# A token table without gates, and first products by terms

### Which function is being tuned?

```python
state = gamma * state + einsum('bhd,bhe->bhde', k[:, :, t], v[:, :, t])   # 4 batches, 8 heads, 768 steps, dim 64
y[:, :, t] = scale * einsum('bhd,bhde->bhe', q[:, :, t], state)
x = y laid out as 3072 tokens x 512
h = x @ w_in                                   # 512 x 2048
P = a[0] + a[1]*h + a[2]*h**2 + a[3]*h**3
Q = 1 + |b[0]|*|h| + |b[1]|*h**2
x = (P / (Q + 1e-6)) @ w_out                   # 2048 x 512
logits = x @ w_gate + modality_bias[modality_id]
e_idx = argmax(logits, axis=1)                 # 8 experts
gate_w = softmax(logits)[e_idx]
for e in range(8):                             # w1: 512 x 1024, w2: 1024 x 512
    out[mask_e] = gate_w[mask_e] * (relu(x[mask_e] @ w1[e]) @ w2[e])
```

### What was edited?

In the opening, `mm1` of the first two hidden tiles is replaced by `mm1_first_two`: six matmuls of constants, then both high x high terms, both terms with `x1_lo`, and both with `win_lo`. The wait for the last state moves behind the first three hidden tiles. VectorE splits the activations first and then three pieces of `win_lo`; GpSimd splits one piece instead of two.

In the routing, VectorE chooses the experts of the first 20 tiles before the last four tiles' logits are there. The payload holds the token number alone; `slot_token` is written right after its sum and signals `tokens_ready`, on which GpSimd gathers. The gates are laid and summed in two halves by matmuls of their own, one half ahead of the first transposes of rows and one behind them. The tables of the blocks are written last. `keep_busy` after the sum has five matmuls instead of six, and two matmuls of constants stand ahead of the last group's transposes.

At the end, SyncE waits for the output's transfers block by block, in place of GpSimd's waits on counted values.

```diff
-                if opening and f % (FT // 2) == 0:
-                    pe.wait_ge(win_hi_done, WCH // 2 if f == 0 else WCH)
-                fs = slice(f * P, (f + 1) * P)
+                if opening and f == FT // 2:
+                    pe.wait_ge(win_hi_done, WCH)
                 for n, (wt, xt) in enumerate(((win_hi, x1_hi), (win_lo, x1_hi), (win_hi, x1_lo))):
-                    if n == 1 and opening and f == 0:
-                        pe.wait_ge(win_lo_pool, 2)
-                        pe.wait_ge(win_lo_dve, 2)
                     if n == 1 and opening and f == FT // 2:
-                        pe.wait_ge(win_lo_dve, WCH - 2)
+                        pe.wait_ge(win_lo_dve, WCH - 1)
                     if n == 2 and f == 0:
                         pe.wait_ge(x1_lo_ready, opened(at(g, GC, GC)))
-                    for kk in range(KT):
-                        t = nc.tensor.matmul(bank_h[f % 2][:], wt[:, kk, fs], xt[:, kk, :],
-                                             start=(n == 0 and kk == 0), stop=(n == 2 and kk == KT - 1))
+                    t = mm1_term(f, n, wt, xt)
                 t.then_inc(h_ready, 1)
+
+            def mm1_term(f, n, wt, xt):
+                for kk in range(KT):
+                    t = nc.tensor.matmul(bank_h[f % 2][:], wt[:, kk, f * P:(f + 1) * P], xt[:, kk, :],
+                                         start=(n == 0 and kk == 0), stop=(n == 2 and kk == KT - 1))
+                return t
+
+            def mm1_first_two():
+
+                pe.wait_ge(win_hi_done, WCH // 2)
+                pe.wait_ge(x1_hi_ready, opened(GC))
+                for f in range(2):
+                    mm1_term(f, 0, win_hi, x1_hi)
+                pe.wait_ge(x1_lo_ready, opened(GC))
+                for f in range(2):
+                    mm1_term(f, 1, win_hi, x1_lo)
+                pe.wait_ge(win_lo_pool, 1)
+                pe.wait_ge(win_lo_dve, WCH // 2 - 1)
+                for f in range(2):
+                    mm1_term(f, 2, win_lo, x1_hi).then_inc(h_ready, 1)
...
+            for _ in range(6):
+                nc.tensor.matmul(bank_a[1][:, 0:P], C("causal"), C("causal"), start=True, stop=True)
+            mm1_first_two()
+            for f in range(2, LAG):
+                mm1(0, f)
             pe.wait_ge(x1_copied, opened(GC))
             pe.wait_ge(state_ready, opened(GC))
-            for f in range(LAG):
-                mm1(0, f)
...
+            for _ in range(2):
+                nc.tensor.matmul(bank_last[GC - 1][:, 0:2 * P], ident, cst[:, 0:2 * P], start=True, stop=True)
...
-                m = nc.tensor.matmul(banks[2][:, 0:3 * 32], r_in_slot[:, t, :],
-                                     r_payload[:, t].rearrange("p a b -> p (a b)"),
-                                     start=(t == 0), stop=(t == TILES - 1))
+                m = nc.tensor.matmul(banks[2][:, 0:32], r_in_slot[:, t, :], r_payload[:, t], start=(t == 0), stop=(t == TILES - 1))
             m.then_inc(slots_summed, 1)
-            keep_busy(6)
+            keep_busy(5)
+
+            def sum_gates(half):
+                pe.wait_ge(gates_laid, half + 1)
+                for t in range(half * TILES // 2, (half + 1) * TILES // 2):
+                    m = nc.tensor.matmul(banks[1][:, 64:128], r_in_slot[:, t, :], r_gates[:, t].rearrange("p a b -> p (a b)"),
+                                         start=(t == 0), stop=(t == TILES - 1))
+                if half == 1:
+                    m.then_inc(gates_summed, 1)
+
+            sum_gates(0)
...
+            transpose_rows(0, 0, 1)
+            sum_gates(1)
             pe.wait_ge(table_ready, 1)
-            transpose_rows(0, 0, 1)
...
+            act.wait_ge(gates_ready, 1)
...
-            for i in range(2):
-                split_win_low(pool, i, win_lo_pool)
+            split_win_low(pool, 0, win_lo_pool)
...
-            pool.wait_ge(table_ready, 1)
-            pool.wait_ge(x2_stored, opened(16 * TILES))
+            pool.wait_ge(tokens_ready, 1)
...
+            pool.wait_ge(table_ready, 1)
...
-            counts = [pool.value_load(halves[0:1, n:n + 1], min_val=TILES // 2, max_val=16) for n in range(4)]
-            for s, count in zip((*e_out, *rows_in), counts):
-                pool.wait_ge(s, 16 * count)
-            pool.sem_inc(all_stored, 1)
...
-            split_win_low(dve, 2, win_lo_dve)
-            split_win_low(dve, 3, win_lo_dve)
             split_x1(0)
+            for i in range(1, WCH // 2):
+                split_win_low(dve, i, win_lo_dve)
...
+            def choose(ts):
+
+                n = ts.stop - ts.start
+
+                def per_tile(a):
+                    return a[:, ts].unsqueeze(2).to_broadcast([P, n, E])
+
+                done(nc.vector.tensor_reduce(r_max[:, ts], logits[:, ts], AX_X, ALU.max))
+                done(nc.vector.tensor_tensor(r_key[:, ts], logits[:, ts], per_tile(r_max), ALU.is_equal))
+                done(nc.vector.scalar_tensor_tensor(r_key[:, ts], r_key[:, ts], -float(E),
+                                                    C("expert").unsqueeze(1).to_broadcast([P, n, E]), ALU.mult, ALU.add))
+                done(nc.vector.tensor_reduce(r_min[:, ts], r_key[:, ts], AX_X, ALU.min))
+                done(nc.vector.tensor_tensor(r_onehot[:, :, ts].rearrange("p e t -> p t e"), r_key[:, ts], per_tile(r_min),
+                                             ALU.is_equal))
+
+            dve.wait_ge(mm2_done, opened(at(GROUPS - 1, FT, 8)))
+            dve.wait_ge(logit_copied, opened(TILES - GC))
+            choose(slice(0, TILES - GC))
+            step(nc.vector.memset(r_expert[:], 0.0))
+            for c in range(GC):
+                copy_logits(GROUPS - 1, c)
             dve.wait_ge(logit_copied, opened(TILES))
-            done(nc.vector.tensor_reduce(r_max[:], logits[:], AX_X, ALU.max))
-            nc.vector.tensor_tensor(r_shift[:], logits[:], per_tile(r_max[:]), ALU.subtract).then_inc(shifted_ready, 1)
-
-            done(nc.vector.tensor_tensor(r_key[:], logits[:], per_tile(r_max[:]), ALU.is_equal))
-            done(nc.vector.scalar_tensor_tensor(r_key[:], r_key[:], -float(E), per_expert(C("expert")),
-                                                ALU.mult, ALU.add))
-            done(nc.vector.tensor_reduce(r_min[:], r_key[:], AX_X, ALU.min))
-            done(nc.vector.tensor_tensor(r_onehot[:].rearrange("p e t -> p t e"), r_key[:], per_tile(r_min[:]),
-                                         ALU.is_equal))
+            choose(slice(TILES - GC, TILES))
...
+            nc.vector.tensor_tensor(r_shift[:], logits[:], r_max[:].unsqueeze(2).to_broadcast([P, TILES, E]), ALU.subtract)\
+                .then_inc(shifted_ready, 1)
...
-            done(nc.vector.reciprocal(r_gate[:], r_gate[:]))
-            done(nc.vector.tensor_copy(r_gate_hi[:], r_gate[:]))
-            step(nc.vector.tensor_copy(r_values[:, :, 1], r_gate_hi[:].bitcast(F32)))
-            step(nc.vector.tensor_tensor(r_values[:, :, 2], r_gate[:], r_gate_hi[:].bitcast(F32), ALU.subtract))
+            dve.wait_ge(logit_copied, opened(TILES))
             done(nc.vector.tensor_tensor(r_in_block[:], C("iota32").unsqueeze(1).to_broadcast([P, TILES, 32]),
                                          r_slot_f[:, 1].unsqueeze(2).to_broadcast([P, TILES, 32]), ALU.is_equal))
             for i in range(TILES // SUM_TILES):
                 ts = slice(i * SUM_TILES, (i + 1) * SUM_TILES)
-                done(nc.vector.tensor_tensor(r_in_slot[:, ts],
+                step(nc.vector.tensor_tensor(r_in_slot[:, ts],
                                              C("iota128").unsqueeze(1).to_broadcast([P, SUM_TILES, P]),
                                              r_slot_f[:, 0, ts].unsqueeze(2).to_broadcast([P, SUM_TILES, P]),
                                              ALU.is_equal))
-                nc.vector.tensor_tensor(r_payload[:, ts],
-                                        r_in_block[:, ts].unsqueeze(2).to_broadcast([P, SUM_TILES, 3, 32]),
-                                        r_values[:, ts].unsqueeze(3).to_broadcast([P, SUM_TILES, 3, 32]),
+                nc.vector.tensor_tensor(r_payload[:, ts], r_in_block[:, ts],
+                                        C("tokenid")[:, ts].unsqueeze(2).to_broadcast([P, SUM_TILES, 32]),
                                         ALU.mult).then_inc(payload_ready, 1)
+
+            dve.wait_ge(slots_summed, 1)
+            nc.vector.tensor_scalar(slot_token[:], banks[2][:, 0:32], NOBODY, None, ALU.add).then_inc(tokens_ready, 1)
+
+            dve.wait_ge(exp_ready, 1)
+            done(nc.vector.tensor_reduce(r_gate[:], r_exp[:], AX_X, ALU.add))
+            done(nc.vector.tensor_scalar(r_gate[:], r_gate[:], 1e-9, None, ALU.add))
+            done(nc.vector.reciprocal(r_gate[:], r_gate[:]))
+            done(nc.vector.tensor_copy(r_gate_hi[:], r_gate[:]))
+            step(nc.vector.tensor_copy(r_values[:, :, 0], r_gate_hi[:].bitcast(F32)))
```

(68 more changed lines are left out.)

### Where does the old version spend its time?

The page is one execution under the profiler, slowest core; times in us unless marked ns, Lnnn a source line. Parts: engine busy times, 40 slices in busy tenths (PEclk is TensorE's granted clock), DMA queues, the critical chain, the costliest instruction groups (busy, mean ns, idle before and its releaser), DMA issues.

```text
span 1078.0 us, 19503 instructions
## 1 busy us (share of the span) xinstructions
PE 1036.5 (96%) x5958; PEld 847.6 (79%) x5959; DVE 704.7 (65%) x741; ACT 536.6 (50%) x850; POOL 694.1 (64%) x505
## 2 busy tenths in 40 slices
PE   7889999999999999999999999789999999999995
PEld 5667878888888888888888887668888888888884
DVE  6799987788878887888788875652433424344221
ACT  3666575557555755575557666142433414334211
POOL 3599889878987898789878999243424334244111
PEclk9899999999999999999999999689999999999998
DMA  8511111121111111111101005244505143350100
GB/s 333 201 40 45 74 40 40 42 77 40 39 42 75 39 39 44 72 39 39 45 33 39 1 1 195 85 147 154 196 23 195 43 181 104 128 195 29 40 28 17
DMA packets 29816, 87.18 MB, mean 81 GB/s; under 512 B 4300, under 2 KB 4428, under 8 KB 27216
## 3 DMA queue, kind: packets, MB, share of 16 engines
q1 hardware_dynamic: 21152, 67.77, 17.5%
q0 software_dynamic: 4880, 12.59, 3.4%
q10 hardware_dynamic: 3744, 6.33, 1.6%
HBM read 76.19 MB, written 13.89 MB: 84 GB/s over the span
## 4 chain that ended last, share of the span: by engine, by line
PE 90%; DVE 3%; ACT 2%; POOL 1%; DMA 1%; issue 1%; SPq 0%; ACTq 0%; DVEq 0%; POOLq 0%
PE bank L545 23%; PE bank L555 16%; PE bank L688 15%; PE bank L710 15%; PE bank L559 8%; PE bank L697 2%; PE bank L483 2%; PE bank L514 2%; PE bank L584 1%; PE bank L672 1%; PE bank L522 1%; PE bank L510 1%; DMA win_raw<-in_moe_w_in 1%; DVE work L1088 1%; PE bank L574 1%
## 5 line engine op out<-in xcount | busy, mean ns | idle before, releaser
L1088 DVE RECIPROCAL work<-work 128x256 f32<-128x256 f32 x192 | 328.5, 1731 | 47.1 <-POOL work L939 47.0
L939 POOL TENSOR_TENSOR work<-work 128x512 f32<-128x512 f32 x96 | 143.5, 1495 | 59.4 <-ACT work L768 59.2
L555 PE MATMUL bank<-wout_hi,g_hi 128*128 128x512 f32 x384 | 156.5, 407 | 1.0 <-issue 1.0
L999 POOL DMA_INDIRECT out<-e_y_sb,slot_token x29 | 29.6, 1019 | 193.3 <-ACT e_y_sb L891 192.2
L555 PE MATMUL bank<-wout_lo,g_hi 128*128 128x512 f32 x384 | 151.1, 394 | 0.0
L951 POOL TENSOR_TENSOR g_lo<-work,g_hi 128x512 fp32r<-128x512 f32 x96 | 128.7, 1340 | 17.9 <-ACT g_hi L783 17.9
L944 POOL TENSOR_TENSOR work<-work 128x512 f32<-128x512 f32 x96 | 131.7, 1372 | 8.8 <-ACT work L776 7.7
L947 POOL TENSOR_TENSOR work<-work 128x512 f32<-128x512 f32 x96 | 131.0, 1365 | 7.5
L783 ACT CAST g_hi<-work 128x512 fp32r<-128x512 f32 x96 | 60.0, 625 | 152.0 <-DVE work L1098 152.0
L688 PE MATMUL bank<-w_parts,x_hi 128*128 x464 | 123.7, 399 | 2.9 <-DVE x_lo L1277 2.9
L710 PE MATMUL bank<-w_parts,h_hi 128*128 x464 | 118.2, 397 | 2.1 <-DVE h_lo L1284 2.1
(11 more groups left out here) (146 smaller groups left out, 1711.0 us busy)
## 6 DMA issues: line engine op xcount, KB each, us to landing
raw<-in_moe_w SPq DMA_DIRECT2D x16, 2048.0 KB, 8.5
att<-in_heads SPq DMA_DIRECT2D x20, 1024.0 KB, 4.8
x_scratch<-tile_rows ACTq DMA_DIRECT2D x24, 256.0 KB, 2.3
win_raw<-in_moe_w_in SPq DMA_DIRECT2D x8, 512.0 KB, 12.4
wout_raw<-in_moe_w_out SPq DMA_DIRECT2D x8, 512.0 KB, 14.9
first_att<-in_heads SPq DMA_DIRECT2D x6, 512.0 KB, 9.4
att<-in_heads SPq DMA_DIRECT2D x2, 512.0 KB, 5.6
rows<-x_scratch,slot_token POOLq DMA_INDIRECT x32, 3.4
```

The costliest lines, as they stand in the source:

```text
L555: nc.tensor.matmul(acc[c][:], g_hi[:, f % 2, c * P:(c + 1) * P], wt[:, f, :], start=(f == 0 and n == 0), stop=False)
L939: nc.gpsimd.tensor_tensor(h_den[:, s], h_den[:, s], h_q2[:, s], ALU.add).then_inc(den_ready, 1)
L1088: nc.vector.reciprocal(den, den).then_inc(recip_done, 1)
```

### How long did it take before?

| what | value |
|---|---|
| time, median of 3 | 1080.54 us |
| profiled execution, its time | 1079.92 us |
| profiled execution, its span | 1078.0 us |
| TensorE busy | 1036.5 us (96%) |
| VectorE busy | 704.7 us (65%) |
| ScalarE busy | 536.6 us (50%) |
| GpSimd busy | 694.1 us (64%) |
| mean granted TensorE clock | 0.979 of full |

### What happened to the run time?

New time over old: 0.9944, so faster.

The changed kernel takes 1072.15 us in the median of five runs (1071.71 to 1074.30), against 1079.82 us (1077.52 to 1082.18) for the kernel before. The ratio is 0.9944, with a 95% interval of 0.9931 to 0.9958: about 6.0 us faster (1079.82 x 0.0056). The profiled execution took 1071.79 us, its span is 1069.9 us.

A forecast was written before the change was run, and what follows sets the result against it. The prediction took TensorE, busy 96% of the span, to bound the kernel, with gains only where it stands still or runs at its lower clock. Sum: 1080.5 - 4.5 - 5 - 0.5 = 1070.5 us; range 1066 to 1075.

The forecast's parts named there:

- 4.5 us in the opening: Opening: high terms start near 24.5 us at the high clock; of 6.4 us, 4.5 us counted as carrying through.
- 5 us in the routing: Routing: rows 4.2 us earlier, tiles chosen early about 1.2 us, against 24 gate matmuls; taken as 5 us net.
- 0.5 us at the end: End of the program: VectorE, GpSimd and SyncE shed a few scalar loads, about 0.5 us.
- the limit: Opening: VectorE still does the state and four more splits until about 34.5 us, so 4.5 us, not 6.4.
- The narrower payload: Routing: four payload products of 0.76 us each shrink to a third of their width, saving 2.0 us.
- the gates moved behind the gather: Routing: gate arithmetic ahead of the payload products goes behind the gather, 0.8 us.
- the token table written first: Routing: the token table no longer waits for block bookkeeping and the gate sums, 1.4 us.
- the gate matmuls: Routing: 24 on TensorE, half before the first transposes, half before the first expert product; cost some 5 us at low clock.
- Choosing 20 of 24 tiles early: Routing: saves about 1.2 us, hidden by fillers at 0.50 clock unless the two new ones hold the clock.
- the two new fillers: Routing: unless they hold the clock, slow fillers ahead of the counts hide the early choice's 1.2 us.
- The strongest way to the other side: Opening fillers fail to hold the clock and gate matmuls delay the first expert product: 1081.5 us; slower had chance 0.03.

### Why was the prediction right in the whole, and wrong in its three terms?

The forecast was 1070.5 us in a range of 1066 to 1075 us, faster with a chance of 0.93. The measured time is 1072.15 us, so direction and range hold. That it lies in the range is in part luck: the end gave 3 us more than it was priced at, and the routing some 4 us less. The forecast gain of 10.0 us, put together as 4.5 us in the opening, 5 us in the routing and 0.5 us at the end, came out as 6.0 us by the ratio of 0.9944 (7.7 us between the medians of the comparison, 1079.82 and 1072.15 us), and differently shared.

The main cause of the measured gain is the end of the program, which the prediction priced at 0.5 us. With only this part of the change, SyncE doing the last waits and GpSimd reading its flags early, the kernel ran at 0.9968 of the kernel before: 3.5 us (2.4 to 4.6 us) of the 6.0 us. The stretch from the last scatter's start to the end of the span fell from 9.27 us to 6.30 us. About 0.8 us of that is two flags that GpSimd read behind the scatter (8.43 us with the flags read early), and about 2 us went when SyncE waited for the transfers in GpSimd's place: the stretch stood at 8.27 us with flags and counts read early and at 8.65 us with waits on constants, against 6.30 us with SyncE waiting. The step that failed is the term "VectorE, GpSimd and SyncE shed a few scalar loads, about 0.5 us"; it counted instructions and not what GpSimd still had to do behind its last scatter. Why GpSimd's waits close later than SyncE's wasn't settled; GpSimd does them all one after another behind the last scatter, while SyncE has the earlier ones behind it by then.

The opening. The prediction, from a first product at 30.6 us and half clock, said that the high terms start near 24.5 us, the last terms of the first hidden tile end near 29.7 us, at the high clock, and that VectorE then limits the gain to 4.5 us. The start (24.61 us), the clock (1.00 from 24.5 to 31.0 us) and the limit were right in kind. The last terms of the first two tiles began at 28.93 us, and the first reciprocal came 4.1 us earlier than in the first trace of the kernel before, and 3.7 us earlier than in another trace with the old opening. This carried through to the last logits. With the opening alone the time fell by 1.9 us (0.9 to 3.0 us), where its trace shows 3.4 us at the last logits, so this term was too large by a quarter in the traces and by more than half in the times; why the two differ stays open, beyond that the traced execution was 2.1 us under its kernel's median, at a mean granted clock of 0.984 where eight of its ten executions had 0.978 to 0.982. What the prediction missed in the traces is a collision: it let VectorE finish the state and four more splits at about 34.5 us. The last two splits took 3.42 us and ended near 35.2 us, because GpSimd, given its first hidden tile earlier, worked beside them from 32.84 us; with TensorE in its old order GpSimd started at 36.08 us and the same splits took 2.36 us. With the new splits but TensorE in its old order the first reciprocal came 2.2 us later than in the changed kernel: most of the gain is the start by terms, the rest that GpSimd no longer splits beside VectorE.

The routing. The narrower payload (0.35 us for 0.76 us, so 1.6 us for four where 2.0 us was forecast), the gates moved behind the gather and the token table written first did nearly what was forecast: the rows were transposed at 691.10 us instead of 701.59 us. Of this 10.5 us, 5.7 us is lead from before the routing, so the rows came 4.8 us earlier within it, where the prediction had 4.2 us, and 1.2 us more for choosing the experts of 20 tiles early. The term of 5 us net, which was taken and not added up, still came out as 1.0 us: from the last logits to the first expert product it took 25.66 us instead of 26.61 us. What was won ahead of the rows was lost behind them: from their transposes to the product it took 6.34 us instead of 2.51 us. The prediction named the gate matmuls as the price. They were cheap (1.66 and 1.51 us), and didn't end last: the second half was done at 693.0 us, and the product started at 697.44 us.

The price was a collision that it didn't look for. The block tables now come after the token table, so VectorE writes them while GpSimd, freed early by the gather, splits an expert weight. One VectorE instruction of 32 columns took 4.77 us beside GpSimd's 4.65 us, and TensorE, which needs the last tables and the low part of the activations that VectorE writes behind it, stood still 4.42 us and began the product at a clock of 0.50. With GpSimd's split held back until the tables are written, that instruction took 0.18 us, the way from the transposes to the product 2.25 us, the stretch fell to 22.83 us, and the kernel to a median of 1065.96 us, by its ratio 9.9 us faster than before. That is about what the prediction had for the whole, but by other terms: 3.5 us of it are the end's. The intervals of 9.9 and 6.0 us overlap slightly, and of the 3.9 us between the two traces' spans 1.6 us lie in the last block, where the changed kernel's clock was 0.58; that this has to do with the collision isn't shown.

That GpSimd's split held VectorE, and through it the product, is shown: one wait of GpSimd was moved and the long instruction was gone. It was there again, 4.78 us beside 4.65 us, in a kernel that differed from the changed one in the opening only. That it is a shared port is what the Trainium skill says (SBUF — State Buffer, "Who interferes with whom"): a `tensor_scalar` from SBUF to SBUF can take the port pair that VectorE shares with GpSimd, and the later of the two blocks wholly. The traces agree that one was blocked: 4.77 us for 0.18 us. The same section says that VectorE instructions with at most one input in SBUF, outside their two-port modes, go on beside GpSimd; here `x_lo`, with its other input in PSUM, took 0.69 us beside the split in the kernel that held it back, and the same 0.69 us in the changed kernel, where no split ran by then. That it is the later one that blocks, the traces don't bear out: by the profile VectorE's instruction had started first, by 0.07 us and in the second kernel by 0.08 us, and it was the one that stood, through both of GpSimd's two instructions.

"Choosing 20 of 24 tiles early" did bring what was forecast (1.2 us), though the prediction doubted it: from the last logits to the start of the scan took 1.35 us (673.13 - 671.78) where it had been 2.76 us (680.25 - 677.49), and behind the fillers, at the sum of the experts' blocks, 1.26 us of that was left (3.86 us for 5.12 us in a trace with the old routing and the same clock). That the two new fillers ahead of the last transposes hold the clock isn't shown: of three traces with them the last logits ran at full clock in two and at half in one; of six without them, at full clock in four and partly at half in two. The strongest way to the other side, fillers that fail to hold the clock in the opening, didn't happen.

### What carries over to other kernels?

When a change lets one engine start earlier, look at what it does next and who runs beside it: here GpSimd's early split held VectorE 4.6 us where the gather had won 4.8 us, and one moved wait made the kernel some 3.9 us faster still by the ratios. Price the last microseconds as a stage of their own, from the last output transfer's issue to the span's end, and try the waits on an idle engine (6.30 us for 8.27 us here). Compare stages between fixed marks (last logits to first product), since one profiled execution can be 2 us from its kernel's median.

### What did the runs show of the hardware that was not expected?

- A VectorE `tensor_scalar` of 128x32 from SBUF to SBUF took 4.77 us beside a GpSimd `tensor_tensor` pair of 4.65 us, and 0.18 us without it. By the profile it had started 0.07 us before GpSimd's, and still was the one that stood. A second kernel's trace shows the same (4.78 and 4.65 us, 0.08 us apart).
- Two `tensor_tensor` splits of 128x1024 took VectorE 4.74 us while GpSimd split pieces of the same weight (1.45 us and 3.37 us), and three took 3.48 us with GpSimd idle. Another two took 3.42 us beside GpSimd's `tensor_tensor` of 128x512 and 2.35 us with GpSimd idle.
- From the last scatter's start to the end of the span it took 8.27 and 8.65 us with GpSimd doing the last waits (one execution each), and 6.30 to 6.35 us with SyncE doing them (four kernels' traces).
- The granted clock of one and the same step changes between executions. The scalings of the last two blocks' outputs started 9.1 us apart in seven kernels' traces and 10.7 us in two, the changed kernel's among them, where the clock was 0.58 from 1054.4 to 1058.0 us.
